# A three-stage kernel on one core: router and attention slots moved by half a tile, and the order of the split products changed

### What is the reference?

```python
# attention, per batch and head, D = 64, S = 768, B = 4, H = 8
state = gamma * state + outer(k[t], v[t]);  y[t] = scale * q[t] @ state
x = y.transpose(0, 2, 1, 3).reshape(3072, 512)
# rational layer: w_in 512 x 2048, w_out 2048 x 512
h = x @ w_in
P = a[0] + a[1]*h + a[2]*h**2 + a[3]*h**3
Q = 1 + abs(b[0])*abs(h) + abs(b[1])*h**2
x = (P / (Q + 1e-6)) @ w_out
# router: top expert of 8, gate_w its softmax weight
logits = x @ w_gate + modality_bias[modality_id];  e = argmax(logits)
out[t] = gate_w[t] * (relu(x[t] @ w1[e]) @ w2[e])
```

### What was edited?

The router's two slots and the attention's three slots of a chunk each come one half tile later, on every engine; the scaling of q and k on GpSimd stays at its tile. `mm1` takes its low part of x last and waits for it only there, and `mm2` takes the low part of g last, over all four chunks, and waits for it only there.

```diff
-        router_slot = {6 * c + n: (n, c) for c in range(GC) for n in range(2)}
-        attention_slot = {6 * c + (2, 3, 5)[n]: (n, c) for c in range(GC) for n in range(3)}
+        router_slot = {6 * c + 1 + n: (n, c) for c in range(GC) for n in range(2)}
+        attention_slot = {6 * c + (3, 4, 6)[n]: (n, c) for c in range(GC) for n in range(3)}
...
             def mm1(g, f):
                 if f == 0:
-                    pe.wait_ge(x1_lo_ready, opened(at(g, GC, GC)))
+                    pe.wait_ge(x1_hi_ready, opened(at(g, GC, GC)))
...
-                terms = [(wt[:, kk, fs], xt[:, kk, :])
-                         for wt, xt in ((win_hi, x1_hi), (win_hi, x1_lo), (win_lo, x1_hi)) for kk in range(KT)]
-                for n, (wt, xt) in enumerate(terms):
-                    t = nc.tensor.matmul(bank_h[f % 2][:], wt, xt, start=(n == 0), stop=(n == len(terms) - 1))
+                for n, (wt, xt) in enumerate(((win_hi, x1_hi), (win_lo, x1_hi), (win_hi, x1_lo))):
+                    if n == 2 and f == 0:
+                        pe.wait_ge(x1_lo_ready, opened(at(g, GC, GC)))
+                    for kk in range(KT):
+                        t = nc.tensor.matmul(bank_h[f % 2][:], wt[:, kk, fs], xt[:, kk, :],
+                                             start=(n == 0 and kk == 0), stop=(n == 2 and kk == KT - 1))
                 t.then_inc(h_ready, 1)
 
             def mm2(g, f):
-                pe.wait_ge(g_lo_ready, opened(at(g, FT, f + 1)))
+                pe.wait_ge(g_hi_ready, opened(at(g, FT, f + 1)))
...
                 for c in range(GC):
-                    cs = slice(c * P, (c + 1) * P)
-                    for n, (gt, wt) in enumerate(((g_hi, wout_hi), (g_hi, wout_lo), (g_lo, wout_hi))):
-                        t = nc.tensor.matmul(acc[c][:], gt[:, f % 2, cs], wt[:, f, :],
-                                             start=(f == 0 and n == 0), stop=(f == FT - 1 and n == 2))
+                    for n, wt in enumerate((wout_hi, wout_lo)):
+                        nc.tensor.matmul(acc[c][:], g_hi[:, f % 2, c * P:(c + 1) * P], wt[:, f, :],
+                                         start=(f == 0 and n == 0), stop=False)
+                pe.wait_ge(g_lo_ready, opened(at(g, FT, f + 1)))
+                for c in range(GC):
+                    t = nc.tensor.matmul(acc[c][:], g_lo[:, f % 2, c * P:(c + 1) * P], wout_hi[:, f, :],
+                                         start=False, stop=(f == FT - 1))
...
-                    n, c = attention_slot.get(2 * f + 2, (None, None))
+                    n, c = attention_slot.get(2 * f + 3, (None, None))
```

### Where does the old version spend its time?

One profiled execution on the slowest core, in us unless ns is written; L12 is line 12 of the kernel. 1 busy time (PEld: TensorE's weight loads), 2 busy tenths in 40 slices (PEclk: granted clock), 3 DMA queues, 4 the chain that ended last, 5 costly groups with the idle time before them and its releaser, 6 DMA issues.

```text
span 1139.8 us, 19755 instructions
## 1 busy us (share of the span) xinstructions
PE 1058.2 (93%) x5925; PEld 871.9 (76%) x5926; DVE 707.2 (62%) x696; ACT 597.9 (52%) x970; POOL 724.2 (64%) x531
## 2 busy tenths in 40 slices
PE   5589999999999999999999999749999999999995
PEld 4467877887788778877887788637888888888884
DVE  2889697669776877787768777475424243345221
ACT  3577666666666665667566766604414143344121
POOL 2398998788968897789778899823334152354121
PEclk9799999999999999999999999959999999999998
DMA  9702111211021102110120000615243251550100
GB/s 240 210 1 56 29 28 40 55 28 29 37 55 28 28 37 46 37 28 37 29 54 0 37 1 1 236 43 183 104 180 105 108 183 35 181 188 29 46 27 16
DMA packets 103466, 80.67 MB, mean 71 GB/s; under 512 B 81660, under 2 KB 81916, under 8 KB 103424
## 3 DMA queue, kind: packets, MB, share of 16 engines
q1 hardware_dynamic: 95088, 61.27, 19.2%
q0 software_dynamic: 4880, 12.59, 3.3%
q10 hardware_dynamic: 3456, 6.29, 1.5%
HBM read 69.65 MB, written 13.89 MB: 73 GB/s over the span
## 4 chain that ended last, share of the span: by engine, by line
PE 82%; DVE 6%; POOL 4%; ACT 3%; issue 2%; SPq 1%; DMA 1%; ACTq 0%; DVEq 0%; POOLq 0%
PE bank L524 21%; PE bank L534 20%; PE bank L652 14%; PE bank L674 14%; PE bank L661 2%; DVE x_lo L1051 2%; PE bank L483 2%; PE bank L508 2%; PE bank L504 1%; PE bank L473 1%; PE bank L556 1%; PE bank L636 1%; POOL work L922 1%; PE bank L499 1%; POOL work L927 1%
## 5 line engine op out<-in xcount | busy, mean ns | idle before, releaser
L1059 DVE RECIPROCAL work<-work 128x256 f32<-128x256 f32 x192 | 331.1, 1737 | 77.7 <-POOL work L922 77.7
L922 POOL TENSOR_TENSOR work<-work 128x512 f32<-128x512 f32 x96 | 145.7, 1517 | 55.7 <-ACT work L756 55.6
L534 PE MATMUL bank<-wout_hi,g_hi 128*128 128x512 f32 x384 | 157.2, 409 | 4.8 <-POOL g_lo L934 2.5
L982 POOL DMA_INDIRECT out<-e_y_sb,slot_token x29 | 29.7, 1023 | 192.3 <-ACT e_y_sb L874 191.1
L534 PE MATMUL bank<-wout_lo,g_hi 128*128 128x512 f32 x384 | 151.5, 394 | 0.0
L534 PE MATMUL bank<-wout_hi,g_lo 128*128 128x512 f32 x384 | 149.9, 390 | 0.0
L927 POOL TENSOR_TENSOR work<-work 128x512 f32<-128x512 f32 x96 | 136.2, 1419 | 14.0 <-ACT work L764 13.7
L930 POOL TENSOR_TENSOR work<-work 128x512 f32<-128x512 f32 x96 | 125.7, 1309 | 7.5
L934 POOL TENSOR_TENSOR g_lo<-work,g_hi 128x512 fp32r<-128x512 f32 x96 | 129.0, 1344 | 1.3 <-ACT g_hi L771 1.3
L524 PE MATMUL bank<-x_hi,win_hi 128*128 128x512 f32 x384 | 109.4, 407 | 19.3 <-DVE x_lo L1051 19.1
L1069 DVE TENSOR_TENSOR work<-work 128x512 f32<-128x512 f32 x96 | 105.4, 1098 | 33.8 <-POOL work L930 31.2
(11 more groups left out here) (163 smaller groups left out, 1913.0 us busy)
## 6 DMA issues: line engine op xcount, KB each, us to landing
raw<-in_moe_w SPq DMA_DIRECT2D x16, 2048.0 KB, 8.6
x_scratch<-tile_rows ACTq DMA_DIRECT2D x24, 256.0 KB, 2.2
qkv<-in_q SPq DMA_DIRECT2D x20, 256.0 KB, 3.3
qkv<-in_k SPq DMA_DIRECT2D x20, 256.0 KB, 4.0
qkv<-in_v SPq DMA_DIRECT2D x20, 256.0 KB, 4.3
win_raw<-in_moe_w_in SPq DMA_DIRECT2D x8, 512.0 KB, 9.0
wout_raw<-in_moe_w_out SPq DMA_DIRECT2D x8, 512.0 KB, 7.0
first_qkv<-in_q SPq DMA_DIRECT2D x4, 256.0 KB, 4.1
```

Of the source, the lines that this page charges most:

```text
L534: t = nc.tensor.matmul(acc[c][:], gt[:, f % 2, cs], wt[:, f, :], start=(f == 0 and n == 0), stop=(f == FT - 1 and n == 2))
L922: nc.gpsimd.tensor_tensor(h_den[:, s], h_den[:, s], h_q2[:, s], ALU.add).then_inc(den_ready, 1)
L1059: nc.vector.reciprocal(den, den).then_inc(recip_done, 1)
```

### How fast was the old version?

| | before |
|---|---|
| time, median of 3 runs | 1148.34 us (1144.86 to 1149.21) |
| profiled execution, its own time | 1141.64 us |
| span of the profiled execution | 1139.8 us |
| granted TensorE clock, mean | 0.974 |
| TensorE products busy | 1058.2 us (93%) |
| GpSimd busy | 724.2 us (64%) |
| VectorE busy | 707.2 us (62%) |
| ScalarE busy | 597.9 us (52%) |

### What was expected?

TensorE was taken to set the pace in the loop over token groups; 8.6 us for x_lo, 5.1 us for the sums and 1 us net gave 14 to 15 us, with 1 us kept for stalls: 1148 - 14 = 1134 us, range 1126 to 1145.

### Did it help?

The edit cost 5.8% of the run time.

The changed kernel took 1215.52 us (1211.88 to 1216.60, 4 runs) against 1148.78 us of the kernel before: a ratio of 1.058, interval 1.055 to 1.062. It is slower by 67 us. The profiled executions differ by 74.5 us (spans 1214.3 and 1139.8 us); the profiled execution of before took 1141.6 us, less than the shortest of its timed runs, 1144.9 us.

The account below looks back on a forecast made before the run.

Parts of the forecast that it names:

- TensorE sets the pace and stops at five boundaries only: Loop over token groups: TensorE's products run without a gap, stopping in two places, once at each of five group boundaries.
- The 8.6 us for the low part of x: First product of a group: eight products ahead cover TensorE's wait for x_lo, which should vanish, 8.6 us in all.
- The 5.1 us for the copied sums: Router's first transposition in a group: the 2.75 us product now before it hides the copies of sums, 5.1 us in all.
- the 1 us estimated for the very start and the last tile: Start and last tile: products precede waits, the 2.5 us for g_lo shrink, sums' copies are less hidden; 1 us net.
- The step that failed: Work between on ScalarE, GpSimd and VectorE must start its chain at the same events as before; 1 us kept for stalls.
- The way to the other side that was named: ScalarE awaits attention output before numerator; g_lo 1.3 us late in 20 chunks loses 26 us: 1160 us; chance of slower 0.07.

### Why was the prediction wrong?

The main cause: the slot change moved the last piece of the attention, the output, half a tile later on TensorE, and two engines that run their programs in order stand waiting behind it with the numerator of the rational function next in line. With this piece alone put back (the output on TensorE, and with it the copy of x on ScalarE and the update of the state on VectorE) and everything else of the change kept, the kernel took 1141.2 us, 0.995 of the kernel before; with the whole change it took 1215.5 us, 1.058 of the kernel before.

The first of the two is GpSimd. There is one buffer for q, k and v, and its reload starts when the output has read it. GpSimd scales the new q and k at a fixed place of its program, which the change did not move, and the numerator is behind it. Before, the output ended 5.6 us ahead of the scaling and GpSimd waited 1.83 us. Two rows of the timeline of before show it, the output's last products (1.16 us from 358.00) and the scaling:

```profile
358.00 1.16 PE L508 MATMUL bank<-qT,state_bd 128*128 128x128 f32 x8
...
364.77 2.04 POOL L916 TENSOR_TENSOR qkv<-qkv,cst 128x512 f32<-128x512 f32 x2 [1.83 <-DMA qkv<-in_v]
```

After, the output ends 5.7 us ahead of the scaling too, but GpSimd is there much earlier in relation to it:

```profile
344.97 1.72 POOL L927 TENSOR_TENSOR work<-work 128x512 f32<-128x512 f32 x1
...
346.80 1.16 PE L508 MATMUL bank<-qT,state_bd 128*128 128x128 f32 x8
...
353.66 2.05 POOL L921 TENSOR_TENSOR qkv<-qkv,cst 128x512 f32<-128x512 f32 x2 [6.97 <-DMA qkv<-in_v]
...
358.40 1.67 DVE L1074 TENSOR_TENSOR work<-work 128x512 f32<-128x512 f32 x1 [7.93 <-POOL work L935]
...
359.99 0.15 DVE L1081 TENSOR_TENSOR logits<-bank,bias_sb 128x8 f32 x1
...
360.29 1.94 PE L473 MATMUL bank<-cst,qkv 128*128 128x128 f32 x8 [2.71 <-DVE logits L1081]
```

Its denominator (line 927) is finished before the output is. Before, ScalarE's copy of x, which waits for the output, stood ahead of ScalarE's denominator and held it back (GpSimd waited 2.42 us for it, until 361.55 us); now the copy stands behind it. So GpSimd stands at the scaling for 6.97 us, VectorE waits 7.93 us for the numerator, and TensorE's transposes 2.71 us for the logits behind it. The interval between outputs rose from 22.7 to 27.0 us. With the scaling one tile later in GpSimd's program the interval fell to 22.9 us, and the time to 1183.7 us (a ratio of 1.028 in place of 1.058), though TensorE then waited 20.5 us for the scaled q and k.

The second is ScalarE: its copy of x waits for the output, ahead of the numerator. Where the denominator stands behind that copy, the delay is absorbed: with the output's piece put back ScalarE waited 82.0 us there, and nothing was lost. In the changed kernel GpSimd gets the numerator late, and at the boundary between groups it works at the same time as VectorE's split of x, which took 6.89 us in place of 3.62. With this copy alone behind the numerator and the high part the time was 1191.0 us (1.038 of the kernel before), and with both moved 1146.9 us, a ratio of 1.000: the two pieces together are, in the sum, the loss against the kernel before. What the new order of products gains by itself, a ratio of 0.989, is not there with both moved; TensorE then waits 15.5 us for the later scaling. What the first group lost, 16.8 us with the change and 9.4 us with the output's piece put back, was not taken apart.

The Trainium skill, "PSUM — Partial Sum Buffer", section "Engine vs sequencer instructions", says that the queues of ScalarE, VectorE and GpSimd are strict FIFO. The traces agree: GpSimd's numerator, whose input ScalarE had written by about 350 us, started only after the scaling, at 355.67 us.

Point by point:

- That TensorE sets the pace and stops at five boundaries only was right for the kernel before, and stopped being right with the change: a loop through the reload became longer than TensorE's work.
- The 8.6 us for the low part of x, which was to vanish because eight products now stand ahead of the wait: right for the order of products alone. In the changed kernel the wait grew to 15.4 us, as the split itself took longer. With the products alone in the new order that wait was 0.2 us and the kernel took 1136.5 us against 1149.1; the gain of 12.6 us is larger than the wait removed, and what the other 4 us are was not taken apart, as the profiled executions of the two differ by only 5.6 us.
- The 5.1 us for the copied sums, which the first product of 2.75 us, now ahead of the transposition, was to hide: the wait went, as reasoned, in the changed kernel and with the output piece put back. Little of it reached the time. With the output put back the four groups after the first were 2.1 us shorter than before in the mean, with the products alone 2.0, so the other slots gave 0.1 us per group in place of 1 us: TensorE there waited 4.8 us for the masked scores and 2.7 us for the logits, with the products alone 0.7 us and nothing. The first group lost: its last output began at 156.6 us, against 151.1 with the products alone and 147.2 before, so that nothing of the 1 us estimated for the very start and the last tile shows at the start.
- The step that failed: "The work between, on ScalarE, GpSimd and VectorE, must start its chain at the same events as before, and I keep 1 us for new stalls". The event that starts the reload and the copy of x is the end of the output, and that moved by one second product, 2.75 us, while GpSimd's place for the scaling and the order on ScalarE did not move with it. The waits were in the profile: 27.4 us of GpSimd for the load, 1.8 us per chunk, said that GpSimd already stood waiting in this loop, and that any delay of the output would reach what stands behind the scaling.
- The way to the other side that was named, ScalarE's wait ahead of the numerator, exists, but not by the route that was named. Moving the copy alone took the ratio from 1.058 to 1.038, 0.02 of 1147 us or some 22 us. That this is near the 26 us at which it was priced is luck: the price was 1.3 us of lateness of g_lo in each of 20 chunks, a figure from no row, while TensorE waited only 2.7 us for g_lo in all, with the copy in either place, and most of the gain lay between the groups (gaps of 49.6 us in the mean without the move of the copy and 45.1 with it, intervals of 27.0 and 27.1). And the larger part, the reload, was not seen.

### What carries over to other kernels?

Before a piece of work is moved on one engine, follow what its end releases: the refill of a single buffer, the engine that waits for the refill, and what stands behind that wait in the engine's own order. A wait that is short and harmless now can mark a loop without slack; a delay of one half tile, 2.75 us, became 4.3 us per chunk here. If a piece must move, move its consumers' places in the other engines' programs too, or put the work that the busiest engine needs ahead of the piece that waits.

### What did the runs show of the hardware?

The same split of x on VectorE, 128x512, took 0.68 us at the shortest, 0.71 us in the median before and 1.78 us in the median after, where GpSimd worked at the same time. With both pieces moved no operation of GpSimd ran during the 20 splits at the five boundaries, and none took over 0.69 us. The Trainium skill, "SBUF — State Buffer", section "Who interferes with whom", says that a VectorE operation on two tensors with both inputs in SBUF contends with GpSimd's reads; the traces agree, 6.89 us for the four splits next to GpSimd's work against 3.62 us with GpSimd idle for part of it. Working at the same time is not enough by itself, though: the first of the four splits near 388 us in the kernel before took 0.71 us while GpSimd was busy.

One stall of TensorE cost more than its length. In the changed kernel TensorE was busy for 5.93 of the 9 us from 431 to 440; from 440 to 446 us it was busy throughout, at a granted clock of 0.54, near the lower level of 1.2 GHz, and from 446 us the clock was 1.00 again (busy us of each engine with the number of instructions, then the granted clock, DMA share and GB/s):

```profile
431.00:440.00 9.00, 5.93 (x25) 4.63 (x24) 7.45 (x5) 5.80 (x11) 8.38 (x6) 0.93 0.40 78
440.00:446.00 6.00, 6.00 (x16) 4.64 (x15) 5.93 (x6) 3.64 (x6) 3.54 (x4) 0.54 0.00 0
446.00:452.00 6.00, 6.00 (x28) 4.91 (x28) 4.36 (x4) 3.64 (x7) 4.92 (x4) 1.00 0.00 0
```

In the six slow microseconds it executed 16 products of 128x512, in the next six 28. Not every stall did this: in the kernel before TensorE idled for 1.70 us at the same boundary, and the granted clock was 1.00 from 386 to 402 us.
